# Expert layers with 416-row units, the second matmul turned round, and its result transposed back later

**Profile.** The page is one execution under the profiler, slowest core; times in us unless marked ns, Lnnn a source line. Parts: engine busy times, 40 slices in busy tenths (PEclk is TensorE's granted clock), DMA queues, the critical chain, the costliest instruction groups (busy, mean ns, idle before and its releaser), DMA issues.

```text
span 807.0 us, 10840 instructions
## 1 busy us (share of the span) xinstructions
PE 748.0 (93%) x3884; PEld 613.9 (76%) x3884; DVE 354.2 (44%) x901; ACT 304.6 (38%) x613; POOL 110.3 (14%) x90
## 2 busy tenths in 40 slices
PE   3649999899999999999999899999999999999992
PEld 1426666688878888788879789888888889898981
DVE  5898897253222252223564146434334342525200
ACT  2338998252222232223353044433433243425210
POOL 3560000000000004000230401110202020201111
PEclk9859999999999999999998999999999999999996
DMA  7904430970000002000625426364545537282222
GB/s 242 347 20 131 140 108 3 338 245 0 1 1 1 0 1 107 0 0 0 249 92 209 146 69 206 96 189 124 140 162 109 207 45 269 37 278 26 27 27 28
DMA packets 40272, 89.19 MB, mean 111 GB/s; under 512 B 6816, under 2 KB 6816, under 8 KB 40224
## 3 DMA queue, kind: packets, MB, share of 16 engines
q1 hardware_dynamic: 33696, 73.73, 26.0%
q0 software_dynamic: 6528, 14.83, 9.8%
HBM read 62.80 MB, written 25.75 MB: 110 GB/s over the span
## 4 chain that ended last, share of the span: by engine, by line
PE 87%; DVE 5%; issue 2%; ACT 2%; DMA 1%; DVEq 0%; POOL 0%; SPq 0%; ACTq 0%; POOLq 0%
PE ps L1415 21%; PE ps L1400 20%; PE ps L1327 17%; PE ps L1317 16%; PE ps L1202 3%; PE ps L1216 3%; PE ps L1240 2%; DVE s_probs L829 2%; PE ps L1388 2%; PE ps L1344 1%; DVE s_probs L797 1%; PE ps L1338 1%; PE ps L1236 1%; DMA out<-y_sb,meta_tok 1%; DVE s_inv L817 1%
## 5 line engine op out<-in xcount | busy, mean ns | idle before, releaser
L1415 PE MATMUL ps<-w_hi,hT_hi 128*128 128x512 f32 x256 | 103.0, 402 | 0.0
L1415 PE MATMUL ps<-w_hi,hT_lo 128*128 128x512 f32 x256 | 100.5, 392 | 0.0
L1415 PE MATMUL ps<-w_lo,hT_hi 128*128 128x512 f32 x256 | 100.3, 392 | 0.0
L1054 DVE TENSOR_TENSOR w_lo<-w_raw,w_hi 128x2048 fp32r<-128x2048 f32 x36 | 82.6, 2294 | 37.0 <-ACT w_hi L648 37.0
L1105 DVE SCALAR_TENSOR_TENSOR hT_lo<-ps,hT_hi 128x448 fp32r<-128x448 f32 (+2 forms) x64 | 39.8, 624 | 122.5 <-ACT hT_hi L686 122.3
L515 POOL DMA_INDIRECT out<-y_sb,meta_tok x32 | 50.5, 1579 | 286.6 <-DVE meta_w L1097 139.1
L938 DVE SCALAR_TENSOR_TENSOR g_sb<-ps,g_sb 128x512 f32<-128x512 f32 x48 | 33.2, 692 | 121.1 <-ACT g_sb L614 120.0
L614 ACT ACTIVATE g_sb<-ps 128x512 f32<-128x512 f32 x48 | 28.7, 598 | 142.6 <-PE ps L1317 142.6
L686 ACT ACTIVATE hT_hi<-ps 128x448 fp32r<-128x448 f32 (+2 forms) x64 | 34.8, 544 | 125.7 <-PE ps L1400 125.7
L504 POOL DMA_INDIRECT expert_rows<-x_rows,slots_i x24 | 26.9, 1120 | 376.2 <-DVE slots_i L1044 369.8
L1327 PE MATMUL ps<-w_hi,gT_hi 128*128 128x512 f32 x192 | 76.5, 398 | 0.4 <-DVE gT_lo L940 0.3
(11 more groups left out here) (161 smaller groups left out, 1188.9 us busy)
## 6 DMA issues: line engine op xcount, KB each, us to landing
w_raw<-w SPq DMA_DIRECT2D x32, 1024.0 KB, 8.8
xg<-expert_rows SPq DMA_DIRECT2D x32, 262.0 KB, 11.3
expert_rows<-pad_rows SPq DMA_DIRECT2D x24, 262.0 KB, 4.8
k_sb<-kT_near SPq DMA_DIRECT2D x8, 704.0 KB, 5.3
w_raw<-w_in SPq DMA_DIRECT2D x4, 1024.0 KB, 7.5
w_raw<-w_out SPq DMA_DIRECT2D x4, 1024.0 KB, 12.7
out<-pad_rows SPq DMA_DIRECT2D x13, 256.0 KB, 9.4
q_sb<-qT SPq DMA_DIRECT2D x8, 384.0 KB, 3.6
```

The source lines that it names most:

```text
L1054: dve.tensor_tensor(piece(w_lo, s, i), piece(w_raw, s, i), piece(w_hi, s, i).bitcast(F32), ALU.subtract).then_inc(ready, 1)
L1415: m = pe.matmul(ps[:, Y_BANKS[t % 2], :], a[:, f, rows_of(t)], w[:, slot, l2_cols(f)], start=(f == 0 and k == 0), stop=(f == HALF_F - 1 an ...
```

**Timings so far.**

| | before |
|---|---|
| median of 3 runs | 805.6 us (804.61 to 806.65) |
| the profiled execution's own time | 808.84 us |
| its span, first to last instruction | 807.0 us |
| PE busy | 748.0 us (93%) |
| ACT busy, DVE busy, POOL busy | 304.6, 354.2, 110.3 us |
| mean granted TensorE clock | 0.967 of 2.4 GHz |
| one of units 1 to 6, start to start | 43.2 us |

**Computes.**

```
h   = attention(q, k, v)                       # 1536 tokens x 512
x   = relu(h @ w_in)**2 @ w_out                # 512 -> 2048 -> 512
top2, top2_w = two best of x @ w_gate + log1p(exp(x @ w_noise)) * noise
for e in range(8):
    for k in range(2):
        mask = top2[:, k] == e
        h = maximum(x[mask] @ w1[e], 0)        # 512 -> 1024
        out[mask] += top2_w[mask, k, None] * (h @ w2[e])   # 1024 -> 512
```

**Change tried.**

`UNIT` goes from 448 to 416, and there are two ways to cut it. Units 0 and 7 keep tiles of 128 rows that overlap (offsets 0, 64, 192, 288). Units 1 to 6 (`WIDE`) take four tiles of 104 rows that do not. In those units layer 2 is turned round: the 128x128 piece of `w2` is stationary and the 416 rows of `hT` move, so that the four accumulations are over four chunks of 128 output columns and the result is transposed. ACT copies each chunk into a new buffer `yT`. During layer 1 of the next unit, behind uses 1, 2, 4 and 5, PE transposes 104 rows of `yT` back (four transposes), and ACT multiplies them by the tokens' weights into `y_sb`, from where POOL stores them as before. SP waits in addition for the split of the present unit's weights before it loads the next ones.

```diff
-UNIT = 448
-ROWS_OFF = [0, 64, 192, 320]
+UNIT = 416
+ROWS_OFF = [0, 64, 192, 288]
+PART = UNIT // 4
+WIDE = range(1, 7)
...
+        yT = Memory(nc, mlp.at, mlp.end).place("yT", [P, DC, UNIT], F32)
...
+        TURN_AT = {1: 0, 2: 1, 4: 2, 5: 3}
...
             def load_rows(u, first, t0, t1):
 
+                n = tile_rows(u)
                 for t in range(t0, t1):
-                    sp.dma_start(xg[:, t, :], expert_rows[bass.ds(first + ROWS_OFF[t], P), :]).then_inc(xg_in, 16)
+                    at = t * PART if is_wide(u) else ROWS_OFF[t]
+                    sp.dma_start(xg[0:n, t, :], expert_rows[bass.ds(first + at, n), :]).then_inc(xg_in, 16)
...
                     sp.wait_ge(e_l2, UT * u)
+
+                    sp.wait_ge(w1_ready, 2 * (u + 1))
+                    sp.wait_ge(w2_ready, 2 * (u + 1))
                     load_weights(u + 1, (u + 1) % 2)
...
+            def chunk_out(u, c):
+
+                act.wait_ge(e_l2, UT * u + c + 1)
+                if c == 0 and u > WIDE[0]:
+
+                    act.wait_ge(e_yrows, yT_count(u))
+                act.activation(yT[:, c, :], ps[:, Y_BANKS[c % 2], 0:UNIT], ACT.Copy).then_inc(e_yT, 1)
+
+            def rows_result(u, s, t):
+
+                n = UT * u + t
+                act.wait_ge(e_yrows, yT_count(u) + t + 1)
+                act.wait_ge(e_meta, 4 * u + 2 * (t // 2) + 2)
+                act.wait_ge(y_stored, 16 * (n - 1))
+                act.activation(y_sb[0:PART, t % 2, :], ps[0:PART, X_BANKS[t % 2], :], ACT.Copy,
+                               scale=meta_w[0:PART, s, t:t + 1]).then_inc(e_y, 1)
...
             for u in range(1, N_EXP):
                 for use in bank_uses(None):
                     hidden_hi(u, use)
+                    if u - 1 in WIDE and use[0] in TURN_AT:
+                        rows_result(u - 1, (u - 1) % 2, TURN_AT[use[0]])
...
+            def layer2_chunk(u, slot, c):
+
+                if u > WIDE[0] or c >= 2:
+                    pe.wait_ge(e_yT, yT_count(u) + c - 1)
+                else:
+                    pe.wait_ge(e_y, UT * u + c - 1)
+                for f in range(HALF_F):
+                    if c == 0:
+
+                        pe.wait_ge(e_h_lo, USES * u + f + 1)
+                    at = l2_cols(f).start + c * P
+                    for k, (a, w) in enumerate(((hT_hi, w_hi), (hT_lo, w_hi), (hT_hi, w_lo))):
+                        m = pe.matmul(ps[:, Y_BANKS[c % 2], 0:UNIT], w[:, slot, at:at + P], a[:, f, :],
+                                      start=(f == 0 and k == 0), stop=(f == HALF_F - 1 and k == 2))
+                m.then_inc(e_l2, 1)
+
+            def output_T(u, t):
+
+                if t == 0:
+                    pe.wait_ge(e_yT, yT_count(u) + DC)
+                if t >= 2:
+
+                    pe.wait_ge(e_y, UT * u + t - 1)
+                for c in range(DC):
+                    m = pe.transpose(ps[0:PART, X_BANKS[t % 2], c * P:(c + 1) * P], yT[:, c, t * PART:(t + 1) * PART], ident[:, :])
+                m.then_inc(e_yrows, 1)
...
                 for use in bank_uses(None):
                     layer1_use(u, u % 2, use)
+                    if u - 1 in WIDE and use[0] in TURN_AT:
+                        output_T(u - 1, TURN_AT[use[0]])
```

More of the change, by code:

```diff
@@ L232, in build @@
         e_l2, e_y, y_stored = sem("e_l2"), sem("e_y"), sem("y_stored")
+        e_yT, e_yrows = sem("e_yT"), sem("e_yrows")
         w_in_v = w_in.rearrange("(c p) f -> p c f", p=P)
@@ L313, in rows_of, with is_wide, new_rows, tile_rows @@
             return slice(ROWS_OFF[t], ROWS_OFF[t] + P)
-        def new_rows(t):
-            skip = P // 2 if t == 1 else 0
+        def is_wide(u):
+            return isinstance(u, int) and u in WIDE
+        def new_rows(u, t):
+            if is_wide(u):
+                return slice(t * PART, (t + 1) * PART), slice(0, PART)
+            skip = ROWS_OFF[t - 1] + P - ROWS_OFF[t] if t > 0 else 0
             return slice(ROWS_OFF[t] + skip, ROWS_OFF[t] + P), slice(skip, P)
+        def tile_rows(u):
+            return PART if is_wide(u) else P
+        def yT_count(u):
+            return DC * (u - WIDE[0])
         block = ctx.enter_context(nc.Block())
@@ L445, in _ @@
                     carry(sp)
-                    load_rows(j, row, 0, UT)
+                    load_rows(N_EXP + j, row, 0, UT)
         @block.gpsimd
@@ L511, in _, with store @@
             scatter(2)
-            def store(n, s, t):
-                pool.indirect_dma_start(out=out, out_offset=bass.IndirectOffsetOnAxis(ap=meta_tok[:, s, t:t + 1], axis=0),
-                                        in_=y_sb[:, n % 2, :], in_offset=None, compute_op=ALU.add,
+            def store(u, n, s, t):
+                rows = tile_rows(u)
+                pool.indirect_dma_start(out=out, out_offset=bass.IndirectOffsetOnAxis(ap=meta_tok[0:rows, s, t:t + 1], axis=0),
+                                        in_=y_sb[0:rows, n % 2, :], in_offset=None, compute_op=ALU.add,
                                         bounds_check=CAP - 1).then_inc(y_stored, 16)
@@ L524, in _ @@
                     pool.wait_ge(e_meta, 4 * u + 2 * (t // 2) + 2)
-                    store(n, u % 2, t)
+                    store(u, n, u % 2, t)
                     pool.wait_ge(y_stored, 16 * (n + 1))
@@ L533, in _ @@
                         carry(pool)
-                        store(t, 0, t)
+                        store(j + N_EXP, t, 0, t)
                         pool.wait_ge(y_stored, 16 * UT * j + 16 * (UT * N_EXP + t + 1))
@@ L1095, in unit_meta @@
                 dve.wait_ge(xg_in, landed)
-                ts = slice(2 * half, 2 * half + 2)
-                dve.tensor_tensor(meta_w[:, s, ts].unsqueeze(2), xg[:, ts, bass.ds(COL_W + e, 1)], own[:, ts].unsqueeze(2),
+                ts, r = slice(2 * half, 2 * half + 2), slice(0, tile_rows(u))
+                mine = ones[r, 0:2] if is_wide(u) else own[:, ts]
+                dve.tensor_tensor(meta_w[r, s, ts].unsqueeze(2), xg[r, ts, bass.ds(COL_W + e, 1)], mine.unsqueeze(2),
                                   ALU.mult).then_inc(e_meta, 1)
-                dve.tensor_copy(meta_tok[:, s, ts].unsqueeze(2), xg[:, ts, COL_TOK:COL_TOK + 1]).then_inc(e_meta, 1)
+                dve.tensor_copy(meta_tok[r, s, ts].unsqueeze(2), xg[r, ts, COL_TOK:COL_TOK + 1]).then_inc(e_meta, 1)
             def hidden_lo(u, use):
@@ L1472, in _ @@
                         input_T(u + 1, t, 64 * (u + 2))
-                    layer2_tile(u, u % 2, t, (lambda f: f + 1) if t == 0 else None)
+                    if u in WIDE:
+                        layer2_chunk(u, u % 2, t)
+                    else:
+                        layer2_tile(u, u % 2, t, (lambda f: f + 1) if t == 0 else None)
             pe.wait_ge(tables_ready, 1)
```

17 lines of the change are left out of this document (12 added, 5 removed).

**Outcome.** Run time went down by 1.7%.

| | before | after |
|---|---|---|
| median of 4 runs on the same chip | 806.12 us (804.61 to 807.49) | 791.54 us (790.87 to 795.85) |
| ratio, 95% interval | | 0.983 (0.981 to 0.986) |
| the profiled execution's own time | 808.84 us | 790.87 us |
| its span | 807.0 us | 789.1 us |
| mean granted TensorE clock | 0.967 | 0.963 |

The change makes the kernel 14.6 us faster, 1.7%. The forecast was 23.4 us faster, 782.2 us, and the measured time lies half a microsecond above the range of 780 to 791.

What follows compares the result with a forecast made beforehand. PE's own time was taken to bound the expert stage. Layer 1 -10.4, turned layer 2 -23.6 and transposes back +10.6 summed to -23.4 us, so 805.6 became 782.2 us, with a range of 780 to 791.

Steps and rivals of the forecast that it cites:

- interpolated 188.7 ns a matmul: Layers 1 and 2: PE cost of a 416-column matmul, interpolated between measured 448 and 256 columns.
- 0.44 us for four transposes: Transposes back, units 1 to 6: 24 groups at 0.44 us each, 10.6 us more.
- The first store of a unit: Units 2 to 6: issued at T+6.7 among the loads, landing at T+15.5; T is the start of layer 1.
- Both rivals on the store chain: Late stores make PE wait: mildly, 796 us, chance 0.22; all four at 9.0 us, 840 us, chance 0.03.
- the one on transposes: Rival: transposes back cost their shown duration, 1.09 us a group, giving 797.7 us; chance 0.05.
- the one on weight loads: Rival: the 195 ns stationary load bounds the short matmuls, giving 790.7 us; chance 0.04.
- the forecast's 38.0: Unit 1 was to take 38.0 us, against 39.8 for units 2 to 6.
- They need 16 us and are wanted at T+20.3: nothing is late: Next unit's weight loads, issued later by SP's new wait, arrive in time; T is the start of layer 1.
- forecast T+1.4: SP's new wait holds the weight issue until the last split ends, 1.4 us into the next unit.
- unit 7's stores, as before: The tail at the program's end: the stores of unit 7, with no change in time.
- extrapolated to 224 columns: Layer 1, second half of unit 0: 256 to 224 columns at the same slope, 13.6 ns less per matmul.
- the bound of 2.0 us: Input transposes of 104 rows, units 1 to 6: taken as 0 change, at most 2.0 us less.

Runs made afterwards that it cites:

- second experiment: Changed kernel without SP's two new waits, with separate weight semaphores for each slot: 786.86 us, 0.976 of before.
- the third: Kernel before with only SP's two new waits added: 806.29 us, 1.001 of before.
- the first: Changed kernel with SP loading the rows of unit u+1 ahead of its weights: 785.98 us, 0.975 of before.
- fourth experiment: Kernel before with the closing loop made for 7 rounds instead of 6, all empty: 806.07 us, 0.999 of before.
- ninth experiment: Kernel with 416-row units, none turned, rows first, plus hT_hi and hT_lo slices spaced 448 columns apart: 799.32 us, 0.991 of before.
- sixth experiment: Turned layer 2 in units kept at 448 rows, tiles of 112, rows loaded ahead of weights: 802.68 us, 0.994 of before.
- fifth: Changed kernel with 416-row units but no unit turned, rows loaded ahead of weights: 800.10 us, 0.993 of before.
- last experiments: Changed kernel with rows first, turned tiles one use earlier, empty closing rounds skipped, hT_hi and hT_lo slices 448 columns apart: 780.03 us, 0.966 of before.

**Why the prediction was right about the sign and wrong about the size.**

**What held.** The interpolated 188.7 ns a matmul was 189.3 in layer 1 and 190.4 in layer 2. The 0.44 us for four transposes, taken from the chain and not from the duration, held for the new ones. Their rows still show 272 ns each, and those of the input transposes 253. The Trainium skill ("TensorE: Matmul & The Clock Gate", Part 4: PE-mode transpose) gives about 275 ns for one in a kernel's context, by which 24 groups would have cost 26 us, an estimate; the trace agrees with the number as a duration, and not as what the chain pays, which is 110 ns. The first store of a unit landed after 8.1 to 9.3 us (forecast 8.6 to 9.0), the others after 4.6 to 5.0. Units 2 to 5 took 39.66 us each and unit 6 39.86, against 39.8; this close an agreement is in part luck, since matmuls longer than forecast (1.1 us in units 2 to 6) and shorter input transposes (1.3 us) cancel. Both rivals on the store chain, the one on transposes and the one on weight loads are false by that. Of unit 1 the forecast's 38.0 appeared as 37.87 once the rows came in time.

**The step that failed** is "They need 16 us and are wanted at T+20.3: nothing is late". It looked at the weights. In the queue the rows stand behind them and are wanted first, by the input transposes ahead of layer 2. Three numbers in it were off. The whole queue took 490.15 to 509.20 = 19.05 us, since the share of the DMA in the earlier trace rows shows when data move, not when the last row's semaphore arrives. The rows are wanted at T+19.9 where layer 1 holds turned tiles, and at T+18.2 in unit 1, which has none: the one unit that the forecast gave 38.0 us has the least time. And the wait on SP pushed the issue to T+1.8 (forecast T+1.4, and for nothing; in units 2 to 4 it was T+0.4 to T+0.9). The kernel before already had little to spare there. Its stretches at the end of unit 1:

```profile
508.00:509.00 1.00, 1.00 (x7) 0.92 (x6) 0.62 (x1) 0.20 (x1) 0.00 (x0) 1.00 0.54 191
509.00:509.60 0.60, 0.60 (x5) 0.56 (x4) 0.00 (x0) 0.00 (x0) 0.00 (x0) 1.00 0.00 0
```

Data moved until 508.5. In the changed kernel they moved until 508.1 (share 0.09 of 508 to 509) and the chain's landing is at 509.2, 1.1 later; by the same lag, an estimate, the rows of before were there at 509.6, for transposes at 510.05. Its trace bears this out: the fourth row load was issued at 497.2 and landed 12.3 us later. With 0.4 us in hand, a layer 1 shorter by 1.2 us had to wait, whatever SP did. Cost: 4.2 us, 2.8 by the wait on SP and the clock that fell behind it, the rest by the shorter unit. The second experiment took away the one part and the third added it to the kernel before; the first took away both. With the rows first the time is 785.98 us, inside the forecast's range.

Another repair was not tested. PE waits for all four row loads of a unit ahead of the first input transposes (in `input_T`, `landed` counts 64 for each unit, 16 per load), though these read only the first tile. In the kernel before, the first of the four landed at 493.3 + 14.0 = 507.3 us and the last at 509.5. It would take a semaphore for each tile.

**The tail** was "unit 7's stores, as before". Unit 6's four stores now fall into unit 7, so eight stand in a row at 5.5 us each from 735.8 on, and the last leaves 1.0 us later than its tile allows in comparison with before. Behind it the closing loop has a seventh round, which no step of the forecast counted though `UNIT` sets it. Stores and what lies behind them cost 2.1 us together. The fourth experiment prices the extra round at 0.4 us of it; the rest of the 1.1 goes with rounds that are dearer with 416 rows, which is left open below.

**Small terms.** The second half of unit 0 was extrapolated to 224 columns with the slope between 256 and 448, 107.2 ns; it took 10.98 / 96 = 114.4, so the slope is smaller below 256, and 0.7 us of gain are missing. The kernel before could have shown it: four matmuls of 192 columns start 0.45 us after the four ahead of them there, at a granted clock of 1.00, and four of 224 columns do the same in the changed kernel. The tiles of 512 columns in units 0 and 7 take 5.57 to 5.60 instead of 5.51, 0.4 us in all, for a reason that the ninth experiment leaves open. The other way, input transposes of 104 columns take 0.36 instead of 0.44: the bound of 2.0 us was right and the 0 was wrong. A router matmul of 16 columns at 104 ns was taken to say that columns don't matter, but input transposes of 112 rows take 0.39 in the sixth experiment. Their moving columns and the partitions they read shrink together, so which of the two counts is not shown.

Sum: 0.6 + 4.2 - 0.2 + 1.4 + 1.1 = 7.1 us, and with the 0.9 of the stage that scatters 8.0. The two profiles differ by 15.6 us from the dense layer's end on, against 23.4, which is 7.8; the remaining 0.2 is rounding of the terms.

**Left open.** Why a round of the closing loop costs 0.6 us in the smaller-unit programs and 0.4 in the kernel before. It goes with the size and not with the turned code: with 448 rows and everything turned (sixth experiment) 13.4 us pass from the last store's issue to the end, no more than in before, and with 416 rows and nothing turned (fifth) 15.1. Also open is what decides when the clock is granted between the dense layer's end and unit 0's second half. The same 72 matmuls take 9.74 us in one profile and 11.15 in another, because four of them need 0.85 us at the lower clock and 0.45 at the higher, and the lower one lasts longer in the second.

**What to carry to other kernels.**

When a stage gets shorter, list each of its transfers with the time at which it is wanted and its place in its queue, and do so for the first and the last turn of the loop apart from the steady one; what is wanted first should stand first in the queue, which here was worth 4 us. A size constant also sets trip counts, buffer strides and the tail: look up every place where it is used. Work that is moved into the next turn of a loop, as the stores were, comes back in the last turn, where nothing follows that could hide it.

**What the runs showed of the hardware.**

- **The same matmuls at another place in SBUF can be 1% slower.** 24 matmuls with `hT` stationary took 5.57 us with slices 416 columns apart (1664 bytes); with 448 (1792 bytes) they took 5.51 in three of the four tiles of units 1 to 6 and 5.60 in the fourth and in unit 7. With `hT` moving, all took 4.57 and 4.51. The edit also moved `y_sb`. The cause is open.
- **The clock after an idle PE.** After 2.64 us without a matmul (in a stretch with PE busy on either side) the granted clock of the next 7 us was 0.82, part of it at 1.2 GHz; after 1.37 us and after 2.03 us in two other kernels it stayed at 1.00, which is 2.4 GHz. Unit 0 has an idle time of 3.08 us ahead of its fourth use; in the kernel before and in the first, second and last experiments matmuls ran at the higher clock behind it for 1 to 2 us and then at the lower.
- **Loads of 104 rows** leave three packets less each than their rows account for. The page by queues, before and after (packets, MB, share of 16 engines):

```profile
q1 hardware_dynamic: 33696, 73.73, 26.0%
```

```profile
q1 hardware_dynamic: 32792, 71.99, 26.0%
```

There are 904 packets less: 24 loads x 24 rows = 576, 8 x 32 rows fewer to prefill = 256, and 72 left, which are 24 x 3. The bytes are accounted for by the rows alone (832 rows of 2096 bytes are 1.74 MB), so the 72 carried next to nothing. The sixth experiment has loads of 112 rows and 33312 packets, 24 x 16 = 384 less than before and none besides; the fifth has only the 256 less (33440). The share of 26.0% is the same, but of a span that is 2.2% shorter. The 72 fit the rule cited ahead, of which the prediction said that no run showed it: by the Trainium skill ("DMA: Bandwidth & Descriptors", "Why a DMA increments its semaphore by 16 and not by 1") each engine that takes part ends with one write to the semaphore, 13 instead of 16 for 104 rows. A store of 104 rows is no shorter: in unit 7 of the changed kernel the four of 104 rows landed after 4.6 to 4.8 us and the four of 128 rows behind them after 4.6 to 4.7. Its queue has as many packets as in before (6528) though its bytes fell from 14.83 to 13.66 MB; with stores of 112 rows, in the sixth experiment, there were 6144, and they landed after 4.5 us.
